# A gated attention and feed-forward kernel: the order of transfers, of the closing passes and of the attention products in a chunk is changed

**Profile.** One profiled execution on the slowest core, in us unless ns is written; L12 is line 12 of the kernel. 1 busy time (PEld: TensorE's weight loads), 2 busy tenths in 40 slices (PEclk: granted clock), 3 DMA queues, 4 the chain that ended last, 5 costly groups with the idle time before them and its releaser, 6 DMA issues.

```text
span 718.9 us, 10857 instructions
## 1 busy us (share of the span) xinstructions
PE 668.4 (93%) x3427; PEld 545.8 (76%) x3427; DVE 413.1 (57%) x696; ACT 288.6 (40%) x581; POOL 117.0 (16%) x163
## 2 busy tenths in 40 slices
PE   8989399976999999999998999999999999999997
PEld 6887287765778877778887778887788877788786
DVE  7676487754557663557662566763566664422423
ACT  2764555432355432355432264532265523222311
POOL 4432123131213200213200212200112100000000
PEclk9999799998999999999999999999999999999999
DMA  7886477255355405344405445505444431100001
GB/s 240 289 218 170 95 183 200 56 169 155 77 141 142 118 31 161 104 140 138 119 27 162 104 121 142 130 17 169 103 126 134 114 101 46 36 1 0 1 1 36
DMA packets 54453, 81.21 MB, mean 113 GB/s; under 512 B 6138, under 2 KB 29882, under 8 KB 54418
## 3 DMA queue, kind: packets, MB, share of 16 engines
q1 hardware_dynamic: 53906, 80.06, 40.7%
q10 hardware_dynamic: 512, 0.70, 0.3%
HBM read 69.96 MB, written 7.55 MB: 108 GB/s over the span
## 4 chain that ended last, share of the span: by engine, by line
PE 66%; DVE 12%; DMA 7%; issue 5%; SPq 5%; ACT 3%; DVEq 0%; ACTq 0%
PE ring L708 41%; PE acc L708 16%; PE ybank L708 4%; SPq L526 3%; PE sbank L708 3%; DMA stage<-in_wab 2%; DMA n_all<-n_d 2%; PE tbank L708 2%; ACT gm L1042 1%; DVE x_raw L1361 1%; DVE hid L1421 1%; DMA qk_s<-in_qkT 1%; DMA stage<-in_wmax 1%; DVE c_part L1315 1%; DVE x1T L1525 1%
## 5 line engine op out<-in xcount | busy, mean ns | idle before, releaser
L708 PE MATMUL ring<-x1T,mx_hi 128*128 128x512 f32 x432 | 155.5, 400 | 20.4 <-DVE hid L1417 12.8
L708 PE MATMUL ring<-xT,ab_hi 128*128 128x512 f32 x384 | 139.7, 404 | 0.0
L1042 ACT ACTIVATE gm<-hid 128x512 fp32r<-128x512 f32 x84 | 53.0, 632 | 199.7 <-DVE hid L1421 138.5
L708 PEld LDWEIGHTS ring<-x1T,mx_hi 128*128 128x128 f32 x432 | 82.2, 190 | 44.4 <-DVE hid L1417 13.2
L663 POOL TENSOR_TENSOR decay_s<-decay_s,causal 128x512 f32<-128x512 f32 x41 | 54.6, 1331 | 347.4 <-DMA qk_s<-in_qkT 336.7
L708 PE MATMUL acc<-gm,wp 128*128 128x512 f32 x384 | 97.5, 396 | 0.0
L1402 DVE TENSOR_TENSOR gm<-hid,gm 128x512 fp32r<-128x512 f32 x84 | 60.3, 718 | 64.4 <-ACT gm L1042 64.4
L708 PE MATMUL ring<-x1T,mx_lo 128*128 128x512 f32 x216 | 85.2, 394 | 0.0
L708 PEld LDWEIGHTS acc<-gm,wp 128*128 128x128 f32 x384 | 71.7, 188 | 16.7
L708 PEld LDWEIGHTS ring<-xT,ab_hi 128*128 128x128 f32 x384 | 72.5, 189 | 13.8 <-ACT xT L1042 0.2
L1042 ACT ACTIVATE left<-ring 128x512 f32<-128x512 f32 x84 | 49.7, 592 | 72.4 <-PE ring L708 72.4
(11 more groups left out here) (175 smaller groups left out, 942.0 us busy)
## 6 DMA issues: line engine op xcount, KB each, us to landing
qk_s<-in_qkT SPq DMA_DIRECT2D x40, 480.0 KB
decay_s<-phi_d SPq DMA_DIRECT2D x41, 256.0 KB, 4.2
vn_s<-in_vn SPq DMA_DIRECT2D x48, 84.0 KB, 3.5
w_raw<-in_w3T SPq DMA_DIRECT2D x7, 512.0 KB, 5.3
e_s<-e_d SPq DMA_DIRECT2D x40, 82.0 KB
y_d<-y_t SPq DMA_DIRECT2D x40, 80.0 KB
out_y<-stage SPq DMA_DIRECT2D x11, 256.0 KB, 2.2
xT<-r_d SPq DMA_DIRECT2D x35, 80.0 KB
```

The source lines that it names most:

```text
L708: return pe.matmul(o, l, r, start=start, stop=stop)
L1042: return act.activation(o, i, ACT.Copy)
```

**Old kernel.**

- time, median of 3: 720.75 us (720.41 to 725.36)
- the profiled execution's own time: 720.6 us
- its span: 718.9 us
- TensorE busy: 668.4 us (93%)
- VectorE busy: 413.1 us (57%)
- ScalarE busy: 288.6 us (40%)
- GpSimd busy: 117.0 us (16%)
- mean granted TensorE clock: 0.985 of full speed

**Task.**

```python
def _attn_ref(q, k, v, i_gate, f_gate, o_gate):
    for t in range(S):
        m_new = np.maximum(f_gate[:, :, t] + m, i_gate[:, :, t])
        f_stab = np.exp(f_gate[:, :, t] + m - m_new)
        i_stab = np.exp(i_gate[:, :, t] - m_new)
        C = f_stab * C + i_stab * np.einsum('bhd,bhe->bhde', vt, kt)
        n = f_stab * n + i_stab * kt
        h_tilde = np.einsum('bhde,bhe->bhd', C, qt)
        denom = np.maximum(np.abs(nq), 1.0)
        y[:, :, t] = sigmoid(o_gate) * h_tilde / denom
...
x = ((x @ w1) * (x @ w2)) @ w3 @ w_out                              # block 1, 1024 hidden
x = np.maximum(np.maximum(x @ w1, x @ w2), x @ w3) @ w_out          # block 2, 768 hidden
```

**Modification.** SyncE: the output gates are brought during the chunk before (at k = 4); `bring_n` is issued ahead of `stack_state`, and `send_r` ahead of `bring_y`. In the first chunk, the pieces 3, 4, 5 and 6 of the weights are loaded ahead of `stack_state` and of the first two loads of the fading, and the pieces 12 and 13 ahead of the last shipments. ScalarE: `x_gate` moves from step 2 of block 2 to step 1, and all `x_hi` stand in step 4. VectorE: `x_whole` moves from step 3 to step 4, and all `x_lo` stand in step 5. TensorE: in each step of block 1 `attend` comes ahead of `block1_out`; `keep` moves from between the two products of the pair to behind them, in step 1 of each chunk and in all steps of the first.

```diff
             def body(c, last_stored):
                 first = isinstance(c, int) and c == 0
                 if not first:
+                    bring_n(c)
                     stack_state(c)
-                    bring_x(c)
+                    send_r(c)
+                    bring_y(c)
+                    bring_r(c)
                 for k in range(2):
                     load_quad(c + 1, k)
                     load_values(c + 1, k)
-                    load_fading(c + 1, k)
+                    if first:
+                        for n in loads_beside[k]:
+                            load_piece(n)
                 if first:
                     stack_state(c)
-                    for k in range(2):
-                        for n in loads_beside[k]:
-                            load_piece(n)
-                elif last_stored:
+                for k in range(2):
+                    load_fading(c + 1, k)
+                if last_stored:
                     store_group(c - 1)
                 for k in range(2, QUADS):
                     load_quad(c + 1, k)
                     if k >= 3:
                         ship(c + 1, k - 3)
                         load_fading(c + 1, k - 1)
+                    if k == 4:
+                        bring_gates(c + 1)
                     load_values(c + 1, k)
                     if first:
                         for n in loads_beside[k]:
                             load_piece(n)
+                if first:
+                    for n in loads_behind[:2]:
+                        load_piece(n)
                 ship(c + 1, QUADS - 3)
...
-                if isinstance(c, int) and c == 0:
-                    for n in loads_behind:
+                if first:
+                    for n in loads_behind[2:]:
                         load_piece(n)
...
             c = CHUNKS - 1
-            bring_x(c)
+            bring_n(c)
+            send_r(c)
+            bring_y(c)
+            bring_r(c)
...
             def hidden_pair(c, i, keeping):
                 for side in range(2):
                     n = 2 * i + side
-                    if side == 1 and keeping:
+                    if side == 1 and keeping and i > 1 and not (isinstance(c, int) and c == 0):
                         keep(c + 1, i - 1)
...
+                if keeping and (i == 1 or isinstance(c, int) and c == 0):
+                    keep(c + 1, i - 1)
...
                     if i >= 1:
-                        block1_out(c, i - 1)
                         if more:
                             attend(c + 1, i - 1, True)
+                        block1_out(c, i - 1)
...
                     hidden_hi(c, AB_TILES + j)
...
-                    if more and j == 2:
+                    if more and j == 1:
                         for u in range(3):
                             x_gate(c + 1, u)
-                    if more and j == 3:
-                        x_hi(c + 1, 0)
-                        x_hi(c + 1, 1)
                     if more and j == 4:
-                        x_hi(c + 1, 2)
+                        for u in range(3):
+                            x_hi(c + 1, u)
...
                     if more and j == 3:
                         for u in range(3):
                             x_opening(c + 1, u)
+                    if more and j == 4:
                         for u in range(3):
                             x_whole(c + 1, u)
-                    if more and j == 4:
-                        x_lo(c + 1, 0)
-                        x_lo(c + 1, 1)
                     if more and j == 5:
-                        x_lo(c + 1, 2)
+                        for u in range(3):
+                            x_lo(c + 1, u)
```

More of the change, by code:

```diff
@@ L510, in bring_r @@
                                          r_d[c, h].partition_broadcast(z - a)).then_inc(x_in[u], 16)
[L512 to L518, removed]
             def stack_state(c):
```

**Predicted.** TensorE sets the pace, busy for 668.4 of 718.9 us, so at most 50.5 us can be won. The terms -10 - 18 - 1 + 5 = -24 us give 697 us, 8 times in 10 between 688 and 709.

**Effect.** The edit saved 3.3% of the run time.

The changed kernel takes 699.42 us (median of 4, 695.83 to 700.17) against 721.88 us before: a ratio of 0.967, 95% interval 0.962 to 0.972, which is 22.5 us less (721.88 us is the median of 4 executions of the kernel before; the three known when the forecast was made gave 720.75). Its profiled execution took 698.67 us, with a span of 696.9 us. TensorE is busy for 666.2 of it (96%; before 668.4), so TensorE stood idle for 30.7 us instead of 50.5.

The account below looks back on a forecast made before the run.

Parts of the forecast that it names:

- The first chunk: First chunk's start: weight pieces issued ahead of state and fading start 6 to 9 us sooner; 8 us won, plus 2 for clock.
- pieces 12 and 13 of the weights: First chunk: these two pieces of the weights come sooner, counted as 1 us won.
- The clock: TensorE's clock no longer falls after waits: 2 us won in the first chunk and 2 us at the turn.
- The turn of the chunks: Waits behind VectorE's first maximum and ScalarE's left copy: 16 of 20.3 us won, plus 2 us for the clock.
- Attention ahead of the output product: TensorE's attention steps: attend waits about 0.9 us in 12 steps, 10 us lost against 5 won by the later keep.
- The forecast's way to a slower kernel: All 40 attention steps: TensorE waits 0.9 us in each, 36 us lost against 29 won, 728 us; slower by over 1%: 0.04.

**Why the prediction was right.**

The forecast was 697 us, between 688 and 709; 699.4 us was measured, 22.5 us less than before where 24 us were forecast. The main cause of the gain is the order in SyncE's queue: what stood in front of a transfer there kept ScalarE or VectorE waiting, and through them TensorE. With TensorE's order put back as it was the kernel took 695.5 us, so transfers and closing passes make all of the gain (26.3 us, from 721.7 us in the runs beside it), and TensorE's new order shows none of it. How much of it the closing passes of ScalarE and VectorE have, which were moved together with the turn's transfers, no run shows; for the transfers speak the rows, in which VectorE's wait of 6.4 us on the denominators is gone.

**The first chunk: forecast 10 us, and 1 us for pieces 12 and 13 of the weights; measured 13.5 us.** The argument was that ScalarE stands on a transfer of 13.88 us of weights behind the state's transfers, so that TensorE waits 11.6 us and its clock falls. With the loads alone moved the kernel took 708.2 us against 721.7, and the wait was 1.9 us. The mechanism was right. The term of the later pieces was sized too small: in the kernel before, ScalarE stood 5.70 us on piece 12, and two waits of TensorE behind it, of 2.30 and 1.35 us, are gone with the loads moved, where 1 us was counted. The interval of the measured gain (9 to 19 us) holds the 11 us of the forecast too, so it is the rows that show this, and not the time.

**The clock.** In the kernel before, after TensorE had stood idle, the granted clock was 0.64 between 75 and 80 us and 0.50, the lower level of 1.2 GHz, between 80 and 85 us; after the change it is 1.00 from 75 to 80 us. Over 60 to 100 us it rose from 0.87 to 0.96; it still falls for a short time behind a wait of 3.0 us (0.80 between 80 and 85 us). The Trainium skill, "TensorE: Matmul & The Clock Gate", section "What's actually happening", gives 1.2 and 2.4 GHz as the clock's two states; the 0.50 and 1.00 of the stretches agree. The 0.64 is a mean over a stretch with both: it was 1.00 from 75 to 76 us, 0.68 from 76 to 77 us and 0.50 from 77 to 80 us. The forecast gave the clock 4 us of the gain; no run separates this from the waits.

**The turn of the chunks: forecast 18 us; measured 12.3 us alone.** At the turn, near the end of a chunk's block 2, the attention's outcome is brought back and closed as the next chunk's input. The argument was that VectorE stands in front of the denominators, which come behind the state and the gates in the queue, and that ScalarE's left copy (of the first of three hidden products, which frees a bank for TensorE) comes late behind the product of x. TensorE's waits for VectorE's first maximum are gone (12.8 to 0 us) in every kernel with the new order. The term was sized too large, for two reasons. The first the forecast did not look for: the gates that now come a chunk earlier are issued in the first chunk ahead of piece 8 of the weights. ScalarE has it 11.2 us after its issue, and TensorE waits 5.0 us for what hangs on it. With nothing but those gates moved behind the loads of the eighth and last group of heads the median went from 709.5 to 704.8 us and the wait to 1.1 us at most, which brings the turn to 16 us by the ratio (0.977) and 18 by the medians; the intervals of the two kernels overlap, so the wait's cause is shown and its price in time is likely. The changed kernel still has this: the same piece comes 10.3 us after its issue, and TensorE waits 2.5 us there. No run tried the later gates in the changed kernel. The second reason is in the reading of the waits: of the 20.3 us that the forecast counted at the turns, 4.1 us stood elsewhere, the 2.30 and 1.35 us behind piece 12 and 0.45 us in the last chunk. And the left copy's wait fell only from 7.5 to 6.2 us with the turn alone; it is 2.7 us in the whole change.

**Attention ahead of the output product: forecast 5 us lost; measured 2.2 us alone and 3.9 us in the changed kernel.** TensorE's small products of attention come in two groups. One (keep) computes what is added to the state, and VectorE's pass over the state takes it out of its bank; the other (attend) writes the next four heads' scores into the same bank. The forecast gave 10 us of new waits against 5 won, because attend now follows keep at once and waits for that pass. The changed kernel shows 7 such waits of 0.70 to 0.77 us (5.1 us in all), where 12 of about 0.9 us were counted. But it is 15.5 us of waits in all, since seven others of up to 3.0 us fall on attend too; the chain shows a late transfer of weights, q or k before those of 3.0, 2.5 and 0.95 us. With keep put back between the products and attend left early the kernel took 695.3 us, the same as with neither moved (695.5 us). So the early attend by itself shows no cost. The forecast's way to a slower kernel (728 us) rested on it, with 0.9 us of waiting in all 40 attention steps; 26 of the 40 steps show no wait.

**How the parts add up.** By the ratios to before, the turn alone (0.983), the first chunk alone (0.981) and TensorE's order alone (1.003) make 1 - 0.017 - 0.019 + 0.003 = 0.967, which is what the whole change measured. Each of the first two has an interval of 0.6% to either side, so this agreement is in part luck. So is how near the forecast came: 24 against 22.5 us is closer than its terms, of which the turn's was 6 us too large, the first chunk's 2.5 us too small and the loss by TensorE's order 1 to 3 us too large. What stays open is TensorE's share: 2 to 4 us of loss, each with intervals that touch or overlap.

**What to carry to other kernels.**

Where one queue carries everything in program order, look for each wait not at the transfer that ended it but at what was issued ahead of it and not yet wanted; and when a load is moved earlier to a place where the queue is full, work out what it pushes back. Price a new order of one engine by the net of its waits over all their names: with attend and keep put back, 13.6 us of waits went from one name and 9.2 us came under another, and the median fell by 3.9 us. Two groups of products that use one bank, with another engine's pass to empty it between them, are better placed apart, with other products between them: side by side they left TensorE idle for 0.70 to 0.77 us each time. Read also where a wait stands before it is put down to a cause: 4.1 of the 20.3 us that the forecast gave to the turn stood elsewhere.

**What the runs showed of the hardware.**

A piece of weights of 384 KB (two issues of 192 KB) was with ScalarE 6.8 us after the start of its issue, and 11.2 us after it where 768 KB had been issued 2 to 3 us earlier. From issue to landing the profile shows 212 and 210 GB/s in these two kernels. An estimate from this: at 210 GB/s the 768 KB take 3.7 us, most of the 4.4 us of delay. The wait of 5.0 us also had its price in the clock, which is 0.90 from 100 to 135 us with it and 1.00 without.

Small products into a bank, VectorE's pass that empties it (0.51 us) and the next products into it left TensorE idle for 0.70 to 0.77 us, seven times in the changed kernel.
